# A two-layer network behind a long convolution: the leaky activation made elementwise, in wider unrolled tiles

**Profile.** The page is one execution under the profiler, slowest core; times in us unless marked ns, Lnnn a source line. Parts: engine busy times, 40 slices in busy tenths (PEclk is TensorE's granted clock), DMA queues, the critical chain, the costliest instruction groups (busy, mean ns, idle before and its releaser), DMA issues.

```text
span 1764.4 us, 28563 instructions
## 1 busy us (share of the span) xinstructions
PE 1713.2 (97%) x9518; PEld 1633.5 (93%) x9518; DVE 1076.2 (61%) x1993; ACT 829.4 (47%) x1768; POOL 13.3 (1%) x23
## 2 busy tenths in 40 slices
PE   8878899999989999999999999999999999999999
PEld 3777888788879999999999999999999999999999
DVE  3644389999945555555555555555555555555554
ACT  2222466778834444444444444444444444444444
POOL 0000000001100000000000000000000000000000
PEclk9988999999989999999999999999999999999999
DMA  7888768998631111111111111111111111111110
GB/s 245 264 256 260 242 185 236 300 309 246 183 102 42 46 42 42 46 55 47 56 46 42 42 42 46 55 53 50 46 42 42 42 49 51 59 43 46 42 42 15
DMA packets 163110, 180.65 MB, mean 102 GB/s; under 512 B 10722, under 2 KB 134556, under 8 KB 163068
## 3 DMA queue, kind: packets, MB, share of 16 engines
q1 hardware_dynamic: 163068, 180.12, 33.4%
HBM read 122.80 MB, written 57.28 MB: 102 GB/s over the span
## 4 chain that ended last, share of the span: by engine, by line
PE 91%; DMA 5%; DVE 2%; issue 1%; ACT 1%; SPq 1%; DVEq 0%; ACTq 0%
PE f_ps L583 10%; PE o_ps L598 10%; PE f_ps L584 10%; PE o_ps L599 10%; PE o_ps L597 10%; PE f_ps L585 10%; PE a_ps L516 4%; PE b_ps L548 4%; PE x_ps L523 3%; PE y_ps L578 3%; PE x_ps L524 3%; PE x_ps L525 3%; PE y_ps L577 3%; DMA spill<-sp_sb 2%; DMA xvb<-in_xv 1%; DMA bd<-Bs 1%
## 5 line engine op out<-in xcount | busy, mean ns | idle before, releaser
L856 DVE SCALAR_TENSOR_TENSOR gl<-f_ps,gh 128x392 fp32r<-128x392 f32 x1024 | 579.4, 566 | 532.7 <-ACT gh L716 527.9
L716 ACT ACTIVATE gh<-f_ps 128x392 fp32r<-128x392 f32 x1024 | 509.5, 498 | 679.7 <-PE f_ps L585 673.5
L583 PE MATMUL f_ps<-zh,w1h 128*128 128x392 f32 x1024 | 354.3, 346 | 1.9 <-DVE zl L848 1.9
L598 PE MATMUL o_ps<-gl,w2h 128*128 128x392 f32 x1024 | 351.5, 343 | 0.0
L599 PE MATMUL o_ps<-gh,w2l 128*128 128x392 f32 x1024 | 350.4, 342 | 0.0
L584 PE MATMUL f_ps<-zl,w1h 128*128 128x392 f32 x1024 | 350.3, 342 | 0.0
L597 PE MATMUL o_ps<-gh,w2h 128*128 128x392 f32 x1024 | 349.7, 342 | 0.1
L585 PE MATMUL f_ps<-zh,w1l 128*128 128x392 f32 x1024 | 347.9, 340 | 0.0
L583 PEld LDWEIGHTS f_ps<-zh,w1h 128*128 128x128 f32 x1024 | 193.3, 189 | 2.1 <-issue 2.1
L584 PEld LDWEIGHTS f_ps<-zl,w1h 128*128 128x128 f32 x1024 | 192.7, 188 | 0.0
L585 PEld LDWEIGHTS f_ps<-zh,w1l 128*128 128x128 f32 x1024 | 192.6, 188 | 0.0
(11 more groups left out here) (66 smaller groups left out, 1745.9 us busy)
## 6 DMA issues: line engine op xcount, KB each, us to landing
xvb<-in_xv SPq DMA_DIRECT2D x64, 392.0 KB
fm<-dft SPq DMA_DIRECT2D x91, 256.0 KB, 3.0
bd<-Bs SPq DMA_DIRECT2D x91, 256.0 KB, 3.5
pq<-bd SPq DMA_DIRECT2D x124, 182.0 KB
spill<-sp_sb SPq DMA_DIRECT2D x48, 288.0 KB, 5.4
A<-spill SPq DMA_DIRECT2D x36, 384.0 KB, 5.3
xgb<-in_xg SPq DMA_DIRECT2D x64, 196.0 KB, 3.4
out<-ob SPq DMA_DIRECT2D x64, 196.0 KB, 1.9
```

The lines of the kernel that those rows point to most:

```text
L583: pe.matmul(ps, w1h[:, w], zh[:, b, :], start=True, stop=False)
L598: pe.matmul(ps, w2h[:, j, :], gl[:, q, :], start=False, stop=False)
L716: act.activation(gh[:, j % 4, :], f_ps[:, j % 4, 0:T], ACT.Relu).then_inc(gh_ready, 1)
L856: dve.scalar_tensor_tensor(gl[:, j % 4, :], f_ps[:, j % 4, 0:T], 0.0, gh[:, j % 4, :].bitcast(F32), ALU.max, ALU.subtract)\
```

**Timings so far.**

- median of 3 runs: 1765.71 us
- the profiled execution: 1766.17 us, span 1764.4 us
- TensorE matmul busy: 1713.2 us (97%), 9518 matmuls
- VectorE busy: 1076.2 us (61%)
- ScalarE busy: 829.4 us (47%)
- GpSimd busy: 13.3 us (1%)
- chain that ended last: PE 91%, DMA 5%, DVE 2%, issue 1%, ACT 1%
- mean granted TensorE clock: 0.986 of full speed
- TensorE busy in 700 to 1700 us: 1000.0 of 1000 us, granted clock 1.00

**Reference program.**

```python
def _attn_ref(x, v, pos_emb, w1, w2):            # x, v: (2, 12480, 128)
    h_filt = (np.maximum(pos_emb @ w1, 0.0) @ w2) * np.exp(-0.01 * pos)[:, None]
    Uf = np.fft.rfft(x * v, n=2 * S, axis=1)
    Hf = np.fft.rfft(h_filt, n=2 * S, axis=0)
    y = np.fft.irfft(Uf * Hf[None], n=2 * S, axis=1)[:, :S, :]
    return x * y

def _moe_ref(x, w_in, w_out, alpha):             # x: (24960, 128), w_in: (128, 2048), w_out: (2048, 128)
    h = x @ w_in
    g = np.maximum(h, 0.0) + alpha * np.minimum(h, 0.0)
    return g @ w_out
```

**Patch.** The linear matrix and its matmuls go, with the transposed weights that it needed. The activation is formed for each chunk as h + (1 - alpha) relu(-h): ScalarE writes `ng` = relu(-h) from PSUM, VectorE writes `gf` = ng * (1 - alpha) + h, ScalarE copies it to the high half `gh`, and the low half `gl` = gf - gh is taken by VectorE for even chunks and by GpSimd for odd ones. The dense part is now 52 tiles: 48 of five units, 488 columns each, and 4 of four units, 390 columns, in buffers of 512 columns (24984 columns in all, where there were 25088). Units are 97 or 98 wide instead of 98. All loops of this part are unrolled, `hidden` runs four chunks ahead of `back`, and the rings of buffers are deeper (f_ps 5, gh and gl 6, pq and bb 4, d3 3). `pairs` does in two operations what took four.

```diff
-T = GN * ROWS
 NG = N2 // GN
+PART = GN * ROWS
+UNITS = NG * B * GN
+SIZES = [GN] + [GN + 1] * 48 + [GN] * 3
+STARTS = [sum(SIZES[:i]) for i in range(len(SIZES) + 1)]
+NT = len(SIZES)
+T = 512
...
+def unit_widths():
+
+    widths = []
+    for i in range(NT):
+        tile = [ROWS - u % GN // 2 for u in range(STARTS[i], STARTS[i + 1])]
+        if sum(tile) % 2:
+            tile[tile.index(ROWS - 1)] = ROWS
+        widths += tile
+    return widths
+
+
+WIDTHS = unit_widths()
+COLS = [sum(WIDTHS[:u]) for u in range(UNITS + 1)]
+RINGS = 4
+D3S = 3
+LAG = 4
+FR = 5
+GR = 6
+NR = 3
 FC = F // 128
-
-
-def build(nc, dft2, posT, w1, w2, winj, wins, xv, dft1, idft2, dft3, xg, w_in, w_inT, w_out, alpha, out):
+CHUNKS = NT * FC
...
+            for q in range(1, CHUNKS, 2):
+                n = width(q // FC)
+                pool.wait_ge(gh_ready, q + 1)
+                pool.tensor_tensor(gl[:, q % GR, 0:n], gf[:, q % 4, 0:n], gh[:, q % GR, 0:n].bitcast(F32),
+                                   ALU.subtract).then_inc(gl_odd, 1)
...
-            pe.wait_ge(aw_ready, WP)
-            for j in range(FC):
-                if j == FC // 2:
-
-                    for p in range(2):
-                        pe.wait_ge(b_stored[p], KTOT[p] * 16)
-                mm = pe.matmul(m_ps[:, 0:D], wTs[:, j, :], w2t[:, j, :], start=(j == 0), stop=(j == FC - 1))
-            mm.then_inc(m_ready, 1)
...
+            def conv(i):
+
+                pe.wait_ge(bb_ready, (STARTS[i + 1] - 1) // GN + 1)
+                for g in sorted({u // (2 * GN) for u in range(STARTS[i], STARTS[i + 1])}):
+                    pe.wait_ge(d3_loaded[g % D3S], (g // D3S + 1) * 16)
+                for u in range(STARTS[i], STARTS[i + 1]):
+                    c, g, n = u // GN, u // (2 * GN), u % GN
+                    q, sign, pair = c % RINGS, n // 2, n % 2
+                    if g == NG - 1 and pair:
+                        re, im_ = pq[:, q, sign, 0, 1, :], pq[:, q, sign, 1, 1, :]
                     else:
-                        re, im_ = bb[:, b, 1 - sign, 0, pair, :], bb[:, b, sign, 1, pair, :]
-                    y = y_ps[:, n * ROWS:(n + 1) * ROWS]
-                    pe.matmul(y, re, d3[:, n, 0, :], start=True, stop=False)
-                    mm = pe.matmul(y, im_, d3[:, n, 1, :], start=False, stop=True)
...
-            def linear_part(b):
-                ps = o_ps[:, b, 0:T]
...
+            def hidden(q):
+                i, j = q // FC, q % FC
+                ps, w, b = f_ps[:, q % FR, 0:width(i)], slice(j * 128, (j + 1) * 128), i % 2
+                high, low = zh[:, b, 0:width(i)], zl[:, b, 0:width(i)]
+                if q >= FR:
+                    pe.wait_ge(gf_ready, q - FR + 1)
+                pe.matmul(ps, w1h[:, w], high, start=True, stop=False)
+                pe.matmul(ps, w1h[:, w], low, start=False, stop=False)
+                pe.matmul(ps, w1l[:, w], high, start=False, stop=True).then_inc(f_ready, 1)
+
+            def back(q):
+                i, j = q // FC, q % FC
+                pe.wait_ge(gl_odd if q % 2 else gl_even, q // 2 + 1)
+                ps = o_ps[:, i % 2, 0:width(i)]
+                high, low = gh[:, q % GR, 0:width(i)], gl[:, q % GR, 0:width(i)]
+                if j == 0 and i >= 2:
+                    pe.wait_ge(o_evac, i - 1)
+                pe.matmul(ps, w2h[:, j, :], high, start=(j == 0), stop=False)
+                pe.matmul(ps, w2h[:, j, :], low, start=False, stop=False)
+                mm = pe.matmul(ps, w2l[:, j, :], high, start=False, stop=(j == FC - 1))
...
+            for q in range(CHUNKS + LAG):
+                i, j = q // FC, q % FC
+                if q < CHUNKS:
+                    if j == 0:
+                        pe.wait_ge(z_ready, i + 1)
+                    hidden(q)
+                if q >= LAG:
+                    back(q - LAG)
+                if j == 6 and i + 1 < NT:
+                    conv(i + 1)
...
+            def negative(q):
+                n = width(q // FC)
+                act.wait_ge(f_ready, q + 1)
+                if q >= NR:
+                    act.wait_ge(gf_ready, q - NR + 1)
+                act.activation(ng[:, q % NR, 0:n], f_ps[:, q % FR, 0:n], ACT.Relu, scale=-1.0).then_inc(ng_ready, 1)
+
+            def g_high(q):
+                n = width(q // FC)
+                act.wait_ge(gf_ready, q + 1)
+                act.activation(gh[:, q % GR, 0:n], gf[:, q % 4, 0:n], ACT.Copy).then_inc(gh_ready, 1)
...
+            z_high(0)
+            for q in range(CHUNKS + 1):
+                i, j = q // FC, q % FC
+                if q < CHUNKS:
+                    negative(q)
+                if q >= 1:
+                    g_high(q - 1)
+                if j == 10 and i + 1 < NT:
+                    z_high(i + 1)
+                if j == LAG and 1 <= i < NT:
+                    evacuate_out(i - 1)
+            evacuate_out(NT - 1)
...
+            def pairs(c):
+
+                q = c % RINGS
+                dve.wait_ge(pq_loaded[q], 32 * (c // RINGS + 1) + (32 if c // 2 == NG - 1 else 0))
+                if c >= RINGS:
+                    dve.wait_ge(conv_ready, tile_of(GN * (c - RINGS + 1) - 1) + 1)
+                dve.tensor_tensor(bb[:, q, 0, :, :, :], pq[:, q, 0, :, :, :], pq[:, q, 1, ::-1, :, :], ALU.add)
+                dve.tensor_tensor(bb[:, q, 1, :, :, :], pq[:, q, 0, :, :, :], pq[:, q, 1, ::-1, :, :],
+                                  ALU.subtract).then_inc(bb_ready, 1)
...
+            def activate(q):
+                i, j = q // FC, q % FC
+                n = width(i)
+                dve.wait_ge(ng_ready, q + 1)
+                if q >= 4:
+                    dve.wait_ge(gl_odd, (q - 3) // 2)
+                dve.scalar_tensor_tensor(gf[:, q % 4, 0:n], ng[:, q % NR, 0:n], oma[:, j:j + 1],
+                                         f_ps[:, q % FR, 0:n], ALU.mult, ALU.add).then_inc(gf_ready, 1)
+
+            def g_low(q):
+                n = width(q // FC)
+                dve.wait_ge(gh_ready, q + 1)
+                dve.tensor_tensor(gl[:, q % GR, 0:n], gf[:, q % 4, 0:n], gh[:, q % GR, 0:n].bitcast(F32),
+                                  ALU.subtract).then_inc(gl_even, 1)
...
+            for q in range(CHUNKS + 1):
+                i, j = q // FC, q % FC
+                ahead = parts_from(i + 1) if i + 1 < NT else []
+                if q < CHUNKS:
+                    activate(q)
+                if q % 2 and q >= 1:
+                    g_low(q - 1)
+                if j in (1, 3) and j // 2 < len(ahead):
+                    pairs(ahead[j // 2])
+                if j == 8 and i + 1 < NT:
+                    gate(i + 1)
+                if j == 12 and i + 1 < NT:
+                    z_low(i + 1)
...
```

More of the change, by code:

```diff
@@ L176, in build @@
         w2l_ready = sem("w2l_ready")
[L177 to L181, removed]
+        d3_loaded = sems("d3_loaded", D3S)
+        pq_loaded = sems("pq_loaded", RINGS)
         bb_ready = sem("bb_ready")
@@ L188, in build @@
         f_ready = sem("f_ready")
+        ng_ready = sem("ng_ready")
+        gf_ready = sem("gf_ready")
         gh_ready = sem("gh_ready")
-        gl_ready = sem("gl_ready")
+        gl_even = sem("gl_even")
+        gl_odd = sem("gl_odd")
         o_ready = sem("o_ready")
@@ L214, in build, with columns, width, tile_of @@
         SP_STORED = NCK // 2 * PIECES * 16
-        W_LOADS = 3 * WL + 1
+        W_LOADS = 2 * WL + 1
         KTOT = [(K1 + 1) // 2, K1 // 2]
         W_FROM = 2 * KEPT
+        def columns(i):
+            return slice(COLS[STARTS[i]], COLS[STARTS[i + 1]])
+        def width(i):
+            return COLS[STARTS[i + 1]] - COLS[STARTS[i]]
+        def tile_of(unit):
+            return next(i for i in range(NT) if unit < STARTS[i + 1])
+        def parts_from(i):
+            return [c for c in range(2 * NG) if tile_of(GN * c) == i]
+        def tables_from(i):
+            return [g for g in range(NG) if tile_of(2 * GN * g) == i]
         def at(g, n):
@@ L381, in load_table, with load_gate @@
             def load_table(g):
-                sp.dma_start(d3[:, :, :, :], dft3[g]).then_inc(d3_loaded, 16)
-            def load_gate(g, b):
-                sp.dma_start(xgb[:, b, :], xg[:, g, b, :]).then_inc(xg_loaded[b], 16)
+                if g >= D3S:
+                    sp.wait_ge(conv_ready, tile_of(2 * GN * (g - D3S + 1) - 1) + 1)
+                sp.dma_start(d3[:, g % D3S, :, :, :], dft3[g]).then_inc(d3_loaded[g % D3S], 16)
+            def load_gate(i):
+                if i >= 2:
+                    sp.wait_ge(zf_ready, i - 1)
+                sp.dma_start(xgb[:, i % 2, 0:width(i)], xg[:, columns(i)]).then_inc(xg_loaded[i % 2], 16)
             for k in range(K1):
@@ L403, in _ @@
                     reload(past - WL)
-            load_table(0)
-            for b in range(2):
-                load_gate(0, b)
+            for g in range(2):
+                load_table(g)
+            for i in range(2):
+                load_gate(i)
```

(152 more changed lines are left out.)

84 lines of the change are left out of this document (13 added, 71 removed).

**Effect.** New time over old: 0.9832, so faster.

The kernel after takes 1737.07 us, the median of 4 runs (1736.45 to 1737.52). Beside it the kernel before took 1765.93 us; the ratio is 0.9832, with a 95% interval of 0.9813 to 0.9851: 29 us faster. The forecast was 1712 us, so about half of the 54 us that it counted on came; the time lies inside the forecast's range of 1697 to 1738, by 1 us.

A forecast was written before the change was run, and what follows sets the result against it. TensorE was taken to bound the dense part: 1249 us before, 1193 after, 56 less (about 35 from linear matmuls, the rest from fewer per-matmul losses), about 2 given back; forecast 1712 us, range 1697 to 1738.

The forecast's parts named there:

- The wider tiles: Dense part: of 56 us less, the rest beyond the linear matmuls' 35, from the loss per matmul paid fewer times.
- TensorE bounds the dense part, before and after: Dense part: TensorE's matmuls stand back to back; the other engines must keep up with 1.45 us a chunk after.
- The three linear matmuls of each tile cost 35 us: Dense part: removing each tile's three linear matmuls gives about 35 of the 56 us saved.
- Each matmul loses a fixed 0.015 us over its columns at 2.4 GHz: Large dense-part matmuls: 0.178 us against 0.163 at 392 columns; the same 0.015 loss makes 0.218 at 488.
- the base: Large matmuls before: twelve of 392 columns start within 2.14 us, 0.178 us each.
- the small matmuls: Each dense-part tile: 8 small matmuls before, at 0.23 us each; 10 in a 488-column tile after.
- Latency at the end and a clock that rises later: Last chunks, and the gap between the parts no longer filled by matrix matmuls: give back about 2 us.
- ScalarE's two passes and VectorE's one and a half: Dense-part chunks: passes at most 597 and 686 ns each, 1.27 and 1.2 us in 1.45; ScalarE's waits may cost a few us.
- GpSimd might bound: Dense-part chunk pairs: if 779 ns scaled, 2.97 us against TensorE's 2.91; with waits 3.05 for 416 pairs, ending at 1786 us.

**Why the prediction was right in direction and too large in size.**

Main cause: the gain of 29 us (from 1765.9 to 1737.1) is the linear part's 192 matmuls, at 0.1793 us each 34 us. The wider tiles, which were to bring 21 us more, brought 4 in the large matmuls, because a matmul of 488 columns starts 0.2233 us after the last one and not 0.218; and 10 us of new waits and slow clock went against both. The forecast of 1712 us was 25 too low: 17 from the wider tiles, the rest from those waits. That the time still lies in the range of 1697 to 1738 us is owed to the range's width: no term of the prediction stood for either.

- *TensorE bounds the dense part, before and after.* Right. It was busy for 999.4 of 1000 us after the change. With 79 of each tile's 96 large matmuls cut from 488 to 480 columns (which leaves out a part of the result) and the other engines' work unchanged, the kernel took 1710.4 us in place of 1737.1, nearly all that the shorter spacing is worth.
- *The three linear matmuls of each tile cost 35 us.* Right. The kernel before with these matmuls alone left out took 1733.2 us (1725.8 to 1740.7) against 1764.9, and its dense part, from the first `hidden` matmul to the last matmul, 1218.6 us against 1251.1.
- *Each matmul loses a fixed 0.015 us over its columns at 2.4 GHz, so 488 columns take 0.218.* This is the step that failed. The wider tiles were to bring 21 us: by the prediction's own figures 17 of them from 1152 matmuls fewer that lose 0.015 us each, and 4 from the 104 columns fewer, which it does not name apart. The 4 came and the 17 did not: what the large matmuls lose over their columns at 2.4 GHz was 98 us before and 98 after, 16 ns each at 392 columns and 20 at 488. Measured by themselves, with every other engine idle, matmuls of 488 columns stood 0.2258 us apart and those of 490 to 496 only 0.2200. So it is the matmul stream and not the busier engines that is slower than expected at 488 columns. A smaller part of the miss is the base: the prediction read 0.178 from two rows, and the mean of the trace before is 0.1793, a loss of 0.016. Of the 5 ns of miss at 488 columns, 1 is the base and 4 the width. Times 4608 matmuls that is 23 us over the prediction's sum for the new dense part; the small matmuls, 0.2235 and not 0.23, gave back 3.
- *Latency at the end and a clock that rises later give back about 2 us.* Too small. Waits, slow clock and drain of the dense part grew from 2.2 to 12.7 us: by 5.6 in the first tile, by 3.6 in the eleven fourth tiles, where `conv` waits 0.33 us for the second part of `pairs`, and by about 1 elsewhere, most of it at the end. The first tile is 7.6 us over its full speed, 4.6 of it in matmuls that start at a granted clock of 1.2 GHz and 3.0 in waits at full clock; in the kernel before it was 2.0. So the clock was rightly named and is a large part of it there. With matmuls put into the 10 us gap ahead of the first tile, that tile fell from 24.9 us to 23.3 only, but 8.7 us of it still passed at half clock (9.6 without them; mean granted clock 0.81 in both), so that run does not tell how much of the tile is due to the gap. The waits between tiles come with the new form of the dense part: in tiles of 390 columns each tile waited 0.31 us, its dense part took 1241.7 us, 23 more than the old form without its linear matmuls, and the whole kernel 1758.7. Elementwise activation, unrolled loops and deeper rings were not tried apart.
- *ScalarE's two passes and VectorE's one and a half fit in the time of a chunk, with ScalarE the tighter.* They fit, but the bounds were too low and the order was the other way: at 488 columns VectorE's activation took 0.72 us, where at most 0.69 was allowed for 512, and ScalarE's copy 0.61 for at most 0.60. In 1000 us VectorE was busy for 822 and ScalarE for 758, and what TensorE waited for in every fourth tile was VectorE's `pairs`.
- *GpSimd might bound, at up to 2.97 us an operation, scaled from 779 ns for 128 columns.* It did not: 1.31 us for 488 columns on average, about 1.24 undisturbed. The 779 ns for 128 columns did not scale, and the prediction was right to take much of it as waiting: in the kernel before, each of those operations started about 0.16 us after a VectorE operation of 0.68 us with two SBUF inputs and ended 0.26 us after it, so some 0.5 of the 0.78 us passed beside that operation. The Trainium skill (GPSIMD Engine Reference, 3.1) gives 4497 ns for 2048 columns of a two-input operation, an estimate of 1.1 us for 488; the trace's 1.24 is near it.
- *What was not seen: GpSimd holds VectorE up.* VectorE's low half `zl`, two operands from SBUF, went from 0.56 us at 392 columns to 1.67 at 488, where `gl` of the same size on VectorE took 0.66. The second operation of `pairs` took 0.68 us where no GpSimd subtraction was running as it started and 1.5 to 1.7 where one was; in both cases of delay the VectorE operation ended about half a microsecond after GpSimd's (0.52 and 0.55 us). Where `pairs` was first, GpSimd's subtraction took 1.72 us in place of 1.24. The activation on VectorE, with one operand in PSUM, took 0.72 us whether GpSimd worked or not. The Trainium skill (SBUF — State Buffer, Who interferes with whom) says that a VectorE instruction with two SBUF inputs contends with a GpSimd one that reads SBUF, and that the later one waits for the whole of the earlier; these numbers agree.

Open: why 488 columns are dearer than 490. It depends on the start column (0.2258 from column 0, 0.2200 from column 8) and on the neighbours: in the run with 480-column matmuls around them, those of 488 that remained in `hidden` took 0.218. No run tells the mechanism, and none moved the 488-column tiles of the kernel itself to start at column 8, which by the blocks measured alone might bring part of the missing gain. Nor was it tried to reorder `pairs` and GpSimd's subtraction: that the 0.33 us waits come from it is read from the traces and not shown by a run.

**What to carry to other kernels.**

Where matmuls stand back to back, a sum of thousands of them hangs on nanoseconds of distance: take the mean of many, and do not carry a loss per matmul from one width to another without a measurement; 48 matmuls appended to a kernel are enough to get one. Count what a change removes apart from what it reshapes, since here the first gave its 34 us and the second a fifth of what it should, and all of that through fewer columns. And before work moves to GpSimd, look for VectorE operations with two SBUF operands that feed TensorE, as they get longer by the GpSimd operation beside them.

**What the runs showed of the hardware that was not expected.**

- The distance of fp32r matmuls is no smooth function of the width: at full clock 213 ns at 472 and 476 columns, 217 at 480, 220 at 482, at 486 and from 490 to 496, 227 to 228 from 504 to 512, and 226 at 488. At 128 and at 192 columns it is 112 ns alike.
- At the half clock there is no such loss: at 1.2 GHz, in the first tile, matmuls of 390 columns start 0.322 to 0.326 us apart, where 390 columns are 0.325.
- In plain fp32 the records of 496 columns stood 0.4157 us apart, 2.4 ns over twice the columns at 2.4 GHz; in fp32r they stood 0.2200 apart, 13 ns over once the columns.
- Two VectorE operations with two SBUF inputs (`zl` and the second of `pairs`) that started early in GpSimd's subtraction ended 0.42 to 0.55 us after it, in all 53 cases from 700 to 1700 us of the kernel after; and a GpSimd operation that started beside such a VectorE one was held up in turn: 1.72 us in place of 1.24 at 488 columns.
